# Tile gates by tanh, weight splitting by transfers, and an earlier split of the second tile's input

## The diff under test

The gates of tiles 0, 1 and 2 are made by tanh and one affine step instead of exp, add, reciprocal and affine; the reciprocals of these tiles are gone from VectorE. Tiles 0 and 2 have gate buffers of their own, and all three are transferred and put through tanh at the start. The scans of tile 1 move from steps 5 and 6 to steps 3 and 4, and the split of its x from step 7 to step 6. Two PSUM buffers for up1 alternate up to step 9 instead of step 7. Eleven of the 16 weight pieces are rounded by a casting transfer, negated by ScalarE, and completed by an adding transfer; GpSimd issues both. VectorE makes the low parts of the first two pieces. The first up1 begins with the first half of x, TensorE runs nine matmuls ahead of it whose result is overwritten, and in the first tile abs waits for one VectorE operation less.

```diff
...
+EARLY_GATES = 3
+AHEAD = 9
...
+        with nc.sbuf_tensor("gate_first", [P, KD, TOK], F32) as gate_first:
+            pass
         x2 = [sb(f"x2_{p}", [P, KD, TOK], F32R) for p in ("hi", "lo")]
...
         def h1_of(n):
-            return h2 if n < STEPS and n % 2 else h1
+            return h2 if n < STEPS + 2 and n % 2 else h1
+        def scan_step(t):
+            return 3 if t == 1 else 5
+        def gate_of(t, k):
+            return (gate_first if t == 0 else y_sb if t == 2 else gate_sb)[:, k, 0:width(t)]
...
-        EARLY = range(1, 6)
+        HI_ACT, HI_DVE, LO_DVE, LO_POOL = (0, 1, 3), (2, 4), (0, 1), (2, 3, 4)
+        SPLIT = len(HI_ACT) + len(HI_DVE)
+        CAST_STEP, NEGATE_STEP, ADD_STEP = -SPLIT, 1 - SPLIT, 2 - SPLIT
...
-            load_f(0, 0)
+            gate_in(sp, 0, 0)
             sp.dma_start(coef[:, 0:8], coefs).then_inc(coef_in, 16)
-            load_x(0)
-            for c in range(2, len(pieces) // 2):
+            x0_in(sp, 0)
+            x0_in(sp, 1)
+            load_piece(sp, 1)
+            for t in (1, 2):
+                for k in range(KD):
+                    gate_in(sp, t, k)
+            for c in range(2, SPLIT):
                 load_piece(sp, c)
-            for k in range(KD):
-                load_f(1, k)
             load_x(1)
...
+            def up1_first():
+                hi_wait(pe, 0)
+                for k in range(KD):
+                    pe.wait_ge(x1lo_first[k], 1)
+                    for c in range(GC):
+                        for part in x1:
+                            nc.tensor.matmul(h1[:, c, 0:HEAD], win[0][0][:, k, c * P:(c + 1) * P], part[:, k, 0:HEAD],
+                                             start=k == 0 and part is x1[0], stop=False)
+                weight_wait(0, 0)
+                for c in range(GC):
+                    for k in range(KD):
+                        last = nc.tensor.matmul(h1[:, c, 0:HEAD], win[0][1][:, k, c * P:(c + 1) * P], x1[0][:, k, 0:HEAD],
+                                                start=False, stop=k == KD - 1)
+                last.then_inc(up1_done, 1)
             def up1(n):
                 t, s = divmod(n, STEPS)
+                if n == 0:
+                    up1_first()
+                    return
                 weight_wait(0, n)
                 if s == 0:
-                    pe.wait_ge(x1lo_ready, t + 1)
-                need(pe, num_done, n - 1 if n <= STEPS else n)
+                    pe.wait_ge(x1lo_ready, t)
+                need(pe, num_done, n - 1 if n <= STEPS + 2 else n)
                 up(h1_of(n), win[0][:2], x1, s, width(t)).then_inc(up1_done, 1)
...
-                    pe.wait_ge(num_done, STEPS)
+                    pe.wait_ge(num_done, STEPS + 2)
...
+            hi_wait(pe, 0)
+            for _ in range(AHEAD):
+                nc.tensor.matmul(y2[:, 0, :], win[0][0][:, 0, 0:P], win[0][0][:, 0, 0:TOK], start=True, stop=True)
...
-            act.preload_act_table_set("natural_log_exp_and_others")
+            act.preload_act_table_set("exp_and_others")
             gate_in(act, 0, 1)
-            for c in range(2):
-                load_piece(act, c)
+            load_piece(act, 0)
+            def tanh_gate(t, k):
+                act.wait_ge((f0_loaded, f_loaded, f2_loaded)[t][k], 16)
+                g = gate_of(t, k)
+                act.activation(g, g, ACT.Tanh, scale=0.5).then_inc(gate_tanh, 1)
...
+                if t < EARLY_GATES:
+                    act.wait_ge(gate_tanh, KD * t + k + 1)
+                    scale, bias = lb_half, lb_mid
+                else:
+                    act.wait_ge(gate_recip, 2 * (KD * (t - EARLY_GATES) + k + 1))
+                    scale, bias = lb_one, lb
+                g = gate_of(t, k)
+                act.activation(g, g, ACT.Identity, scale=scale[:, k:k + 1], bias=bias[:, k:k + 1]).then_inc(gate_ready, 1)
...
+            def negate_piece(c):
+                hi, lo, _ = piece_of(c)[1]
+                act.wait_ge(w_rounded[c], 16)
+                act.activation(lo, hi.bitcast(F32), ACT.Copy, scale=-1.0).then_inc(w_negated, 1)
...
-            def linear_parts(n):
-                h = h1_of(n)[:, :, 0:wide(n)]
+            def linear(n):
                 act.wait_ge(up1_done, n + 1)
                 need(act, num_done, n)
-                act.activation(lin_sb[:, :, 0:wide(n)], h, ACT.Identity, scale=a_coef[3], bias=a_coef[2]).then_inc(lin_done, 1)
-                need(act, rest_done, n - 1)
-                act.activation(q_sb[:, n % 2, :, 0:wide(n)], h, ACT.Abs, scale=b1).then_inc(abs_done, 1)
-            def reciprocal(n):
-                q, r = (z[:, n % 2, :, 0:wide(n)] for z in (q_sb, r_sb))
+                act.activation(lin_sb[:, :, 0:wide(n)], h1_of(n)[:, :, 0:wide(n)], ACT.Identity, scale=a_coef[3], bias=a_coef[2]).then_inc(lin_done, 1)
+            def absolute(n):
+                act.wait_ge(up1_done, n + 1)
+                need(act, back_done if n - 2 < STEPS else rest_done, n - 1)
+                act.activation(q_sb[:, n % 2, :, 0:wide(n)], h1_of(n)[:, :, 0:wide(n)], ACT.Abs, scale=b1).then_inc(abs_done, 1)
+            def positive(n):
+                q = q_sb[:, n % 2, :, 0:wide(n)]
                 act.wait_ge(signed_done, n + 1)
                 act.activation(q, q, ACT.Abs).then_inc(q_done, 1)
+            def logarithm(n):
+                q, r = (z[:, n % 2, :, 0:wide(n)] for z in (q_sb, r_sb))
                 act.wait_ge(q_done, n + 1)
                 g1lo_wait(act, n - 2)
                 act.activation(r, q, ACT.Ln, bias=q_one).then_inc(ln_done, 1)
+            def power(n):
+                r = r_sb[:, n % 2, :, 0:wide(n)]
                 act.wait_ge(ln_done, n + 1)
                 act.activation(r, r, ACT.Exp, scale=-1.0).then_inc(recip_done, 1)
+            def reciprocal(n):
+                positive(n)
+                logarithm(n)
+                power(n)
             for k in range(KD):
-                exp_gate(0, k)
-            round_piece(0)
+                tanh_gate(0, k)
             act.wait_ge(coef_ready, 1)
             for k in range(KD):
                 affine_gate(0, k)
-                if k == 0:
-                    round_piece(1)
+            round_piece(0)
             for k in range(KD):
                 act.wait_ge(scanned, k + 1)
                 act.activation(x1[0][:, k, 0:HEAD], hid_sb[:, k, 0:HEAD], ACT.Copy).then_inc(x1hi_first[k], 1)
-            for c in range(2, EARLY.stop + 1):
-                round_piece(c)
+                if k == 0:
+                    round_piece(1)
+            for t in (1, 2):
+                for k in range(KD):
+                    tanh_gate(t, k)
             for n in range(GROUPS + LAG_DOWN2 + STEPS):
                 t, s = divmod(n, STEPS)
...
                     x2_round(t - 1)
                 if layer1(n - LAG_RELU):
                     squares(n - LAG_RELU)
-                if layer1(n):
-                    linear_parts(n)
-                if s == 7 and t + 1 < TILES:
+                if n == 1:
+                    absolute(n)
+                    linear(n)
+                    reciprocal(n - 1)
+                elif 0 < n < STEPS:
+                    positive(n - 1)
+                    linear(n)
+                    logarithm(n - 1)
+                    absolute(n)
+                    power(n - 1)
+                elif layer1(n):
+                    linear(n)
+                    absolute(n)
+                if n == 0:
+                    act.preload_act_table_set("natural_log_exp_and_others")
+                if s == 7 and 1 < t + 1 < TILES:
                     x1_round(t + 1)
-                if layer1(n - 1) and n < GROUPS:
+                if STEPS <= n < GROUPS:
                     reciprocal(n - 1)
-                if n == 0 or STEPS <= n + 1 < len(pieces):
-                    round_piece(n + 1 if n else STEPS - 1)
                 if n == 0:
-                    exp_gate(1, 0)
-                if s == 1 and t + 1 < TILES:
+                    round_piece(3)
+                if by_transfers(n - NEGATE_STEP):
+                    negate_piece(n - NEGATE_STEP)
+                if n in (2, 3):
+                    affine_gate(1, n - 2)
+                if n == STEPS - 2:
+                    x1_round(1)
...
+                if n < STEPS:
+                    rest = relu_sb[:, :, 0:HEAD]
+                    need(dve, g1lo_first, n)
+                    nc.vector.scalar_tensor_tensor(out=rest, in0=q, scalar=Q_ONE, in1=hi.bitcast(F32), op0=ALU.add, op1=ALU.mult).then_inc(back_done, 1)
+                    dve.wait_ge(back_done, n + 1)
+                    nc.vector.scalar_tensor_tensor(out=rest, in0=p, scalar=a_coef[0], in1=rest, op0=ALU.add, op1=ALU.subtract).then_inc(rest_done, 1)
+                    return
...
+            def round_piece(c):
+                hi, _, raw = piece_of(c)[1]
+                dve.wait_ge(w_loaded[c], 16)
```

(181 more changed lines are left out.)

## The program it belongs to

```python
sig = 1.0 / (1.0 + np.exp(-f_logit))
f = lower_bound + (1.0 - lower_bound) * sig
for t in range(6080):
    h = f[:, t] * h + (1.0 - f[:, t]) * x[:, t]
    y[:, t] = h
# block 1, on y
h = y @ w_in
P = a[0] + a[1]*h + a[2]*h**2 + a[3]*h**3
Q = 1.0 + abs(b[0])*abs(h) + abs(b[1])*h**2
y = (P / (Q + 1e-06)) @ w_out
# block 2
r = np.maximum(y @ w2_in, 0.0)
out = (r * r) @ w2_out
```

## The kernel as it stood

| | before |
|---|---|
| median of 3 runs | 1110.44 us (1110.18 to 1111.62) |
| time of the profiled execution | 1110.56 us |
| its span in the trace | 1108.7 us |
| TensorE matmul (PE) busy | 1055.2 us, 95% |
| VectorE (DVE) busy | 976.0 us, 88% |
| ScalarE (ACT) busy | 886.4 us, 80% |
| GpSimd (POOL) busy | 246.4 us, 22% |

### Profiler output for the unedited kernel

How to read it: one execution, slowest core, us unless ns; L and a number is a source line. 1 busy time by engine, 2 the same in 40 slices (tenths; PEclk the granted TensorE clock), 3 DMA queues, 4 the chain that set the end, 5 groups by cost and what they waited for, 6 DMA issues and landing times.

```text
span 1108.7 us, 12085 instructions
## 1 busy us (share of the span) xinstructions
PE 1055.2 (95%) x4608; PEld 875.5 (79%) x4608; DVE 976.0 (88%) x818; ACT 886.4 (80%) x894; POOL 246.4 (22%) x108
## 2 busy tenths in 40 slices
PE   3757999999999999999999999999999999999998
PEld 2546887888888888888888888888888888888887
DVE  7997999999999999899899899899999999887722
ACT  6766987878878887888888788888888887878664
POOL 1323341212122221212121222212121222212000
PEclk9888999999999999999999999999999999999999
DMA  9100000000001001001000000000000100000000
GB/s 328 46 19 20 1 19 20 17 10 29 20 9 29 20 10 29 1 20 38 1 20 21 19 20 20 20 20 20 20 20 10 29 20 1 1 20 0 1 20 20
DMA packets 16601, 27.83 MB, mean 25 GB/s; under 512 B 1185, under 2 KB 6049, under 8 KB 16545
## 3 DMA queue, kind: packets, MB, share of 16 engines
q1 hardware_dynamic: 15856, 25.80, 7.3%
q10 hardware_dynamic: 688, 1.28, 0.3%
HBM read 20.84 MB, written 6.23 MB: 24 GB/s over the span
## 4 chain that ended last, share of the span: by engine, by line
PE 85%; DVE 10%; issue 3%; ACT 2%; DMA 0%; POOL 0%; DVEq 0%; ACTq 0%
PE h L221 43%; PE y L221 42%; DVE p_sb L462 2%; DVE lin_sb L459 2%; DVE g_hi L469 1%; DVE q_sb L471 1%; DVE gate_sb L428 1%; DVE p_sb L478 1%; ACT q_sb L364 1%; DVE g_lo L480 0%; DVE relu_sb L475 0%; DVE hid_sb L434 0%; ACT lin_sb L362 0%; DVE x_lo L447 0%; DMA gate_sb<-f_logit_dram 0%
## 5 line engine op out<-in xcount | busy, mean ns | idle before, releaser
L561 POOL TENSOR_TENSOR g_lo<-relu_sb,g_hi 128x1024 fp32r<-128x1024 f32 (+1 forms) x85 | 203.4, 2393 | 708.4 <-ACT q_sb L364 694.1
L221 PE MATMUL h<-x_hi,win_hi 128*128 128x512 f32 (+1 forms) x768 | 301.6, 393 | 32.2 <-DVE x_lo L502 16.1
L221 PE MATMUL y<-g_hi,wout_hi 128*128 128x512 f32 (+1 forms) x768 | 301.2, 392 | 18.2 <-POOL g_lo L554 14.4
L221 PE MATMUL h<-x_lo,win_hi 128*128 128x512 f32 (+1 forms) x768 | 300.3, 391 | 0.0
L221 PE MATMUL h<-x_hi,win_lo 128*128 128x512 f32 (+1 forms) x768 | 300.2, 391 | 0.0
L221 PE MATMUL y<-g_lo,wout_hi 128*128 128x512 f32 (+1 forms) x768 | 300.2, 391 | 0.0
L221 PE MATMUL y<-g_hi,wout_lo 128*128 128x512 f32 (+1 forms) x768 | 299.9, 391 | 0.0
L346 ACT ACTIVATE relu_sb<-h 128x1024 f32<-128x1024 f32 (+1 forms) x96 | 97.8, 1018 | 142.1 <-PE h L221 124.9
L221 PEld LDWEIGHTS h<-x_hi,win_hi 128*128 128x128 f32 x768 | 146.6, 191 | 63.5 <-issue 21.1
L221 PEld LDWEIGHTS y<-g_hi,wout_hi 128*128 128x128 f32 x768 | 145.9, 190 | 50.8 <-issue 16.6
L459 DVE TENSOR_TENSOR lin_sb<-lin_sb,h 128x1024 f32<-128x1024 f32 (+1 forms) x96 | 115.2, 1200 | 70.4 <-ACT q_sb L364 70.3
(11 more groups left out here) (42 smaller groups left out, 957.7 us busy)
## 6 DMA issues: line engine op xcount, KB each, us to landing
gate_sb<-f_logit_dram SPq DMA_DIRECT2D x22, 256.0 KB, 2.6
hid_sb<-x_dram SPq DMA_DIRECT2D x11, 512.0 KB, 3.8
out_dram<-y_sb SPq DMA_DIRECT2D x10, 512.0 KB, 2.8
wout_raw<-moe_w_out_dram SPq DMA_DIRECT2D x8, 512.0 KB, 10.1
win_raw<-moe_w_in_dram SPq DMA_DIRECT2D x6, 512.0 KB, 9.2
win_raw<-moe_w_in_dram ACTq DMA_DIRECT2D x2, 512.0 KB, 6.9
out_dram<-y_sb SPq DMA_DIRECT2D x2, 256.0 KB, 2.0
hid_sb<-x_dram SPq DMA_DIRECT2D x1, 448.0 KB, 7.1
```

Of the source, the lines that this page charges most:

```text
L221: last = nc.tensor.matmul(dst, w[wi], m[mi], start=start and i == 0, stop=stop and i == 2)
L561: nc.gpsimd.tensor_tensor(lo, act2, hi.bitcast(F32), ALU.subtract).then_inc(g2lo_done, 1)
```

## Expected

The prediction took VectorE to bound the ramp before TensorE's busy stretch from 111 us; 6 + 8 + 5 = 19 us, less 1 us, gave 1110.4 - 18 = 1092 us, with a range of 1084 to 1102.

## Measured

Run time went down by 1.6%.

The kernel after took 1093.23 us, the median of four runs (1092.10 to 1094.19), against 1110.50 us for the kernel before: a ratio of 0.9841, with a 95% interval of 0.9826 to 0.9857. That is 17.3 us less. The profiled execution took 1094.19 us, the longest of the four, with a span of 1092.4 us (before 1110.56 and 1108.7). Executions of one kernel differ by 0.6 to 4 us here, so a difference of about 1 us between two kernels is not resolved.

What follows compares the result with a forecast made beforehand.

Steps and rivals of the forecast that it cites:

- The start, 6 us: Ramp before the first up1: scans begin about 5 us earlier with tanh, and the first up1 ends 6 us earlier.
- Steps 1 to 7, 8 us: First tile: reciprocals gone and abs waiting less cut a step from 8.1 to about 6.7 us, 8 us over six steps.
- The change to the second tile, 5 us: Tile change: 5 us taken of 13.8 us of TensorE and up1 waits, since VectorE has other work in part of it.
- The share of the second PSUM buffer: Tile change: up1 waits 7.8 us in three waits for VectorE to free the PSUM buffer, counted within the 13.8 us.
- 1 us off for the table load and ScalarE's wait for a transfer: Subtracted from the 19 us sum: 1 us for the added table load and ScalarE waiting on a casting transfer.
- Nothing can be gained after 111 us: From 111 us on TensorE is busy near full clock with matmuls untouched, so only the ramp before can give time.
- The transfers only cost: Weight-piece transfers: no term of the gain came from them, only ScalarE's wait within the 1 us off and a feared stall.
- The feared stall of 2 to 3 us at each piece: First tile: late or slowly issued transfers stall ScalarE two or three us at each of eleven pieces, giving about 1115 us.

## Afterwards

### Why the prediction was right, and where its steps missed

The prediction said 1092 us, a gain of 18; the kernel took 1093.2, a gain of 17.3. The main cause is the shorter ramp before TensorE's unbroken work, where VectorE's chain set the pace: with only the first scans made late by reciprocals again, the kernel took 1098.7 us (5.4 more), and with the early abs, the missing reciprocals, the second PSUM buffer and the early split undone together it took 1103.1 us (9.8 more). The two were not run together, so that they add to 15.2 us is not shown. The total was partly luck: it held 4.5 us too much for steps 1 to 7 and left out 3.5 us that came at the second change of tile, and these nearly cancelled.

In what follows a step is counted from VectorE's first operation on its up1 (steps 0 to 7 are the first tile, 8 to 15 the second), and the lead is how much earlier a step starts in the kernel after than in the kernel before. In the two profiled executions it is 5.1 us at step 0, 7.8 at step 7, 12.7 at step 12 and 16.2 at step 17.

- **The start, 6 us.** Nearly right: the first up1 ends at 15.26 us instead of 20.37, 5.1 us earlier, and 5.4 us were lost when the first scans alone were made late. The first scan began 4.0 us earlier (7.23 us for 11.23) and not 5, since it now waits for the transfer of x.
- **Steps 1 to 7, 8 us, as 1.4 us in each of six steps.** Mis-sized: the lead grew by 2.7 us there, or 3.5 without the loss of 0.8 that the prediction took off apart. A plain step did fall from 8.1 to 6.6 us. But the reciprocals stood in three steps only, 2 to 4, and in two of these the scans, moved forward, took their place: a step with a scan takes 8.4 us before and after, and abs is ready by then, early or late. So steps 3 and 4 became 0.3 us longer each, step 1 became 1.0 longer, and only steps 2, 5 and 6 became shorter, by 1.6, 1.8 and, with the split of x (1.1 us) now in it, 0.8 us. The prediction said itself that the reciprocals partly filled the wait of abs, and yet it multiplied one step's saving by six.
- **The change to the second tile, 5 us.** Right in size: the lead grew by 5.0 us from step 7 to step 12, and with the scans and the split of x put back to their old steps the kernel took 1096.4 us (3.2 more), with TensorE's wait for the low part of x at 6.1 us instead of 2.7. The share of the second PSUM buffer was wrong: without it in steps 8 and 9 the kernel took 1092.6 us, no more than with it, because the up1 of step 10 stands behind a down1 that waits for GpSimd.
- **1 us off for the table load and ScalarE's wait for a transfer.** Right: a table load of 1.28 us and a wait of ScalarE of 1.84 us for the first casting transfer stand on the critical path, and the lead falls by 0.8 us from step 0 to step 2.
- **Nothing can be gained after 111 us.** Wrong: the lead grew by 3.5 us from step 12 to step 17. There the kernel before had a second gap at a change of tile, of 2.3 us, with 12 matmuls behind it of which about half ran at half clock (4.38 us in all), hidden in a slice that reads 9 tenths. VectorE had no idle time there, with the reciprocals of the next tile behind it and two operations stretched by 1.1 us each, to 2.4 us, by GpSimd's subtraction of weight pieces. Neither cause was isolated. But the same gain, 3.7 us from step 14 to 17, stands in the traces of three kernels that have neither: one with the transfers undone, so that GpSimd subtracts again but in steps 0 to 12, one with four other parts of the change undone, and one with both. So it does not hang on the transfers as such.
- **The transfers only cost.** Wrong: with rounding and subtraction of the eleven later pieces given back to ScalarE and GpSimd, at the same steps, the kernel took 1097.0 us (3.8 more). Each subtraction by GpSimd in the first tile held up VectorE's g_hi, its rounded result, by 1.1 to 1.4 us. This 3.8 us is not all a part of the gain, as the kernel before subtracted at other steps, none of them from 2 to 7. The feared stall of 2 to 3 us at each piece did not come: a casting transfer landed in a median of 4.2 to 4.4 us, an adding one in 6.9 to 7.5, and after the first one (1.84 us) ScalarE waited for none.

The parts do not add. The four undone together cost 9.8 us, but singly 1.5 (abs late), 0.6 (reciprocals), -0.6 (one PSUM buffer) and 3.2 (split late), of which the first three are no larger than the spread of the runs of one kernel. With the reciprocals alone put back the chain was 3.6 us behind at step 5. TensorE's bursts in the ramp run at either of its two clock levels, and the later start met the higher one: 12 matmuls took 3.1 us from first start to last end in the place of 5.5. The Trainium skill, in "TensorE: Matmul & The Clock Gate", section "HAM oscillation — how this bites in real kernels", describes matmul bursts with waits between them that fall back to the lower clock. The traces show such bursts, but agree only in part: after waits alike, of 2.7 us, the matmuls began every 0.43 us in one kernel and every 0.23 us in the other, so which level a burst meets was not fixed by its own wait. The costs of single edits in such a ramp can therefore not be summed.

The Trainium skill, in "SBUF — State Buffer", section "Who interferes with whom", says that a VectorE instruction with two SBUF inputs contends with a GpSimd one that reads SBUF, and the one that issues second waits. The traces agree: in the kernel with the transfers undone g_hi, with two SBUF inputs, took 2.23 us when it was issued during GpSimd's subtraction and 1.14 alone, while the operation ahead of it, with one input in PSUM, kept 1.14 beside the same subtraction.

### What to carry to other kernels

In a chain of one engine, walk through the steps one by one before multiplying a saving: where another operation (a scan, a split) fills the time that was freed, nothing is given back. Read the changes of tile in the whole trace, also where a slice reads 9 tenths: a gap of 2 us with a burst partly at half clock behind it does not show there. And weigh what runs on GpSimd by what it does to the VectorE operation beside it, not by its own busy share.

### What the runs showed of the hardware

- Putting a delay of 3.6 us into the chain cost 0.6 us at the end, as TensorE's clock met the later bursts at its higher level; the executions of the kernel with the late start lay at 1096.0 and 1098.6 to 1098.9, of which only the first was profiled, so that the cause of this spread was not looked into.
- VectorE's cast of a 128x1024 piece took 0.69 us alone and 2.21 us while GpSimd subtracted a piece.
- GpSimd took about 0.8 us to issue a casting transfer of 512 KB and 1.23 to 1.36 us for an adding one, together 2.0 to 2.2 us for a piece, little less than the 2.4 us of the subtraction that they replaced; but VectorE's g_hi kept its 1.14 us beside them.
